# Dense batches: gate logits per quarter of the tokens, turned by VectorE; the attention sums and the next softmax at other steps

## The chip, the cores and the metric

The kernel runs on one core of one Trainium2 chip. The metric is the device time of one execution in microseconds, lower is better; the number to beat is the median of three runs of the kernel before, 1206.68 us (1205.55 to 1207.21).

## The reference

Eight batches of 512 tokens and 32 state rows go through a two-way attention; its 4608 rows go through a dense MLP with `h - tanh(h)`, and the result through a mixture of eight experts in which each row takes its best expert.

```python
scores = x @ state.T / 8;  a = softmax(scores, -1);   xread = a @ state
scores2 = state @ x.T / 8; a2 = softmax(scores2, -1); sread = a2 @ x
x = rows of concat([xread, sread])           # 4608 x 512
h = x @ w_in;  x2 = (h - tanh(h)) @ w_out    # d_ff 2048
logits = x2 @ w_gate                         # 8 experts
e = argmax(logits);  gate = softmax(logits)[e]
out = gate * (relu(x2 @ w1[e]) @ w2[e])
```

## The kernel before

One program for the five engines, synchronised by hand with semaphores. The work has two stages. The **dense stage** (the first 700 us or so) runs over 9 batches `t` of 16 steps `f` each, numbered through as `c = 16 t + f`. Batches 0 to 7 hold 512 tokens each; the last one (`t == B`, 256 columns) holds the state rows of all batches. The **expert stage** then walks over tiles of 128 tokens that are gathered by expert.

In each dense step TensorE (`block.tensor`, the loop over `c`) does three things in order: `first_product(c)`, six products of 512 columns that give `h` for 128 of the 2048 columns of d_ff; `second_product(c - 3)`, twelve products; and `side_work(c)`, whatever the neighbouring batches need. All products are issued by the helper `mm` in line 1177, so in the profile they are told apart by tile names: `ps<-A,G` is the first product, `ps<-g_hi,wout` and `ps<-g_lo,wout` the second, `ps<-win,sT` is `make_G`, `ps<-xr,sT` is `scores`, `ps<-xn,sp` is `sum_x`, `ps<-xx,wg` is `gate_logits`. The transposes have lines of their own: `turn_E2` 1197, `turn_sread` 1224, `turn_logits` 1241.

The other engines follow the same steps. ScalarE takes `tanh` of step `c` (`tanh_of`, lines 667 to 671), then `g_hi_of(c - 1)` (677), then the side copies of the step. VectorE takes `h_less_tanh(c)` (lines 1029, 1032, 1034; its last instruction releases `g_made`), then its side work. GpSimd makes `g_lo` (581) and two passes of the softmax, `shift` (506) and `normalize` (511). Two waits tie TensorE to them: `first_product(c)` waits until `g_made` has counted `c - 1` steps, that is until VectorE is done with step `c - 2`, since the bank of `h` is used in turn; and `second_product(c)` waits for `g_lo_made`.

Side work of batch `t` in the kernel before, on TensorE: step 0 turns the sums of the attention (`turn_sread`) and ranks the entries of batch `t - 2` (`ranks`); steps 1 to 3 make `G`; step 4 makes the gate logits of batch `t - 1`, as four products of 512 columns with 32 weights each, one per 128 of the 512 features, each into 32 partitions of its own of the bank P0; step 6 turns them with four transposes, after ScalarE copied them to SBUF (`logits_copy`, 681); steps 9, 12, 13 and 15 make the scores, the first part of `G`, the turned exponentials and the sums `sum_x` of batch `t + 1`. VectorE adds the four parts up in step 7 (`make_logits`, 958), chooses the best expert and counts in step 8 (`best_expert`, 971 to 983), and does the softmax of the next batch in steps 9 to 14. SyncE's queue, in order: rows of batch `t - 1` out (`store_rows`), columns of `x` of batch `t + 1` in (`load_xT`), which share the buffer `xr`.

Of the kernel before, what the change touches and what calls it, by code (L numbers as in the profile page):

```python
# [23 lines left out]
def attention_moe_kernel(nc, x_rows, x_cols, state_cols, w_in, w_out, w_gate, w_experts, out):  # L24
# [54 lines left out]
    TW = TABLE // P  # L79
    x2_dram = nc.dram_tensor("x2_rows", [TOK + 1, DM], F32).ap()  # L80
    table = nc.dram_tensor("expert_tokens", [TABLE, 2], I32).ap()

    with ExitStack() as ctx:
# [33 lines left out]
        a_back = xx[:, 0:1024]  # L117
# [9 lines left out]
        x2T_last = xr[:, 1024:2048].rearrange("p (k s) -> p k s", k=K)  # L127

# [10 lines left out]
        LT = [Araw[:, 2048 * ((t + 1) % 2):2048 * ((t + 1) % 2) + 512] for t in range(B + 1)]  # L139
        LT_last = sread_buf[:, 0:256]  # L140
# [24 lines left out]
        logits = sb("logits", [P, C, E], F32)  # L165
# [106 lines left out]
        LT_copied = sem("LT_copied")  # L272
        LT_turned = sem("LT_turned")
# [80 lines left out]
        def _(sp):  # L354
# [108 lines left out]
        def _(pool):  # L463
# [17 lines left out]
            nc.gpsimd.iota(token[:, 0:B * C].rearrange("p (b c) -> p b c", b=B), [[T, B], [P, C]],  # L481
                           base=0, channel_multiplier=1).then_inc(consts_made, 1)
            for j in range(P // NS):
                pool.wait_ge(consts_made, 9 + j)
                nc.gpsimd.iota(token[NS * j:NS * (j + 1), B * C:NT], [[T * (P // NS), NT - B * C]],
                               base=j * T + S, channel_multiplier=1).then_inc(consts_made, 1)
            pool.wait_ge(consts_made, 9 + P // NS)
# [68 lines left out]
            for c in range(FC * (B + 1)):  # L556
# [52 lines left out]
        def _(act):  # L609
# [69 lines left out]
            def logits_copy(t, to):  # L679
                act.wait_ge(logits_done, t + 1)  # L680
                nc.scalar.copy(to, P0[:, 0:to.shape[1]]).then_inc(LT_copied, 1)

# [68 lines left out]
            for h in range(2):  # L751
                act.wait_ge(first_back, h + 1)
                nc.scalar.copy(A_hi[0][:, h, :], a_back[:, 512 * h:512 * (h + 1)]).then_inc(first_A_hi, 1)
            chunk_hi_of(1)

            for c in range(FC * (B + 1)):
# [763 lines left out]
```

## Time and profile before

| | |
|---|---|
| three runs, median (lowest to highest) | 1206.68 us (1205.55 to 1207.21) |
| profiled execution, first to last instruction (span) | 1206.2 us |
| TensorE busy | 1161.8 us (96% of the span) |
| VectorE, ScalarE, GpSimd busy | 714.7, 655.3, 514.3 us |
| chain that ended last | 79% on TensorE, 10% on VectorE |
| mean granted clock of TensorE | 0.991 |

The profile is of one execution and gives it by its span; the runs are timed apart from it, without a profile. A busy TensorE is one with a product in flight; the products overlap, so what a step costs is read from the distance between the starts of its first product and the next step's. In the timeline a row merges instructions of one kind that follow each other, and the brackets at its end give idle time before it and what ended it.

### The profile page before, as it was taken

What the parts mean: (1) busy time and instruction counts of PE and PEld (TensorE: products, weight loads), DVE (VectorE), ACT (ScalarE), POOL (GpSimd) and SP (SyncE); (2) the same over time, 40 slices, a digit from 0 to 9 for tenths busy, and PEclk for the clock granted to TensorE, in tenths of its full rate; (3) what the DMA queues carried; (4) which work ended last, traced back from release to release, by engine and by line L of the source; (5) the groups of instructions that cost most, each with busy time, mean ns of one, the idle gap of its engine ahead of it and who ended that gap; (6) DMA issues with size and microseconds to landing.
All of it is one profiled execution on the core that took longest, in us unless ns stands there. A gap on an engine that the chain in (4) does not pass through costs nothing.

```text
span 1206.2 us, 19527 instructions
## 1 busy us (share of the span) xinstructions
PE 1161.8 (96%) x6326; PEld 912.9 (76%) x6327; DVE 714.7 (59%) x952; ACT 655.3 (54%) x1147; POOL 514.3 (43%) x378
## 2 busy tenths in 40 slices
PE   5899999999999999999999999999999999999995
PEld 4577777777777777777777778888888888878884
DVE  3887898888987888889775769000505141472300
ACT  2777676676775767767755653333333333333332
POOL 2353234334343343333424246444546464554543
PEclk8999999999999999999999999999999999999998
DMA  8211201212012111120001425111424242462110
GB/s 323 66 68 38 70 1 38 70 38 71 1 38 70 38 37 34 38 70 1 15 21 53 139 96 164 60 40 44 147 79 139 80 136 75 134 218 84 62 44 33
DMA packets 54397, 89.68 MB, mean 74 GB/s; under 512 B 16832, under 2 KB 34882, under 8 KB 53316
## 3 DMA queue, kind: packets, MB, share of 16 engines
q1 hardware_dynamic: 35140, 68.76, 17.7%
q0 software_dynamic: 7568, 20.03, 4.9%
q10 hardware_dynamic: 11632, 0.15, 0.5%
q8 instruction: 33, 0.54, 0.2%
q14 instruction: 24, 0.20, 0.1%
HBM read 70.21 MB, written 20.02 MB: 75 GB/s over the span
## 4 chain that ended last, share of the span: by engine, by line
PE 79%; DVE 10%; ACT 3%; POOL 2%; DMA 2%; issue 2%; SPq 0%; ACTq 0%; DVEq 0%; POOLq 0%
PE ps L1177 74%; DVE u L1032 3%; PE ps L1434 3%; DVE u L1034 1%; DVE u L1029 1%; PE ps L1250 1%; POOL g_lo L581 1%; POOL xx L506 1%; DMA wg<-in_w_gate 1%; ACT u L670 1%; ACT u L667 1%; DVE G L944 1%; PE ps L1197 1%; ACT big L671 1%; DVE r L885 1%
## 5 line engine op out<-in xcount | busy, mean ns | idle before, releaser
L1177 PE MATMUL ps<-W,A 128*128 (+1 forms) x1872 | 447.0, 394 | 1.8 <-ACT A L719 1.3
L1177 PEld LDWEIGHTS ps<-W,A 128*128 128x128 f32 x1872 | 345.5, 188 | 71.7 <-issue 2.8
L581 POOL TENSOR_TENSOR g_lo<-u,g_hi 128x512 fp32r<-128x512 f32 (+1 forms) x144 | 178.1, 1237 | 412.0 <-PE ps L1177 264.9
L1177 PE MATMUL ps<-g_hi,wout 128*128 128x512 f32 x1024 | 337.7, 391 | 0.0
L1177 PEld LDWEIGHTS ps<-g_hi,wout 128*128 128x128 f32 x1024 | 192.2, 188 | 40.9
L1177 PE MATMUL ps<-A,G 128*128 128x512 f32 x768 | 208.4, 407 | 15.3 <-DMA wg<-in_w_gate 8.5
L1032 DVE COPY_PREDICATED u<-big,th 128x512 f32<-128x512 uint8 (+1 forms) x144 | 204.6, 1421 | 21.4 <-DVE u L1029 12.2
L1177 PEld LDWEIGHTS ps<-A,G 128*128 128x128 f32 x768 | 139.4, 191 | 84.5 <-issue 40.5
L1177 PE MATMUL ps<-g_lo,wout 128*128 128x512 f32 x512 | 199.2, 389 | 0.0
L1018 DVE CAST W<-xn 128x1024 fp32r<-128x1024 f32 x28 | 21.5, 767 | 269.6 <-PE ps L1177 269.4
L667 ACT ACTIVATE u<-ps 128x512 f32<-128x512 f32 (+1 forms) x144 | 83.0, 576 | 147.3 <-PE ps L1177 116.2
L1029 DVE SCALAR_TENSOR_TENSOR u<-u,ps 128x512 f32<-128x512 f32 (+1 forms) x144 | 93.8, 651 | 97.4 <-ACT big L671 96.9
L713 ACT ACTIVATE th<-ps 128x1024 f32<-128x1024 f32 x39 | 40.0, 1027 | 136.1 <-PE ps L1177 136.1
L725 ACT ACTIVATE sread<-ps,put 128x512 f32<-128x512 f32 x39 | 26.9, 689 | 159.9 <-PE ps L1177 151.0
L1177 PEld LDWEIGHTS ps<-g_lo,wout 128*128 128x128 f32 x512 | 96.2, 188 | 20.5
L538 POOL TENSOR_TENSOR A<-xx,A 128x512 fp32r<-128x512 f32 x40 | 54.8, 1369 | 114.5 <-ACT xx L709 111.3
L543 POOL TENSOR_TENSOR A<-u,A 128x1024 fp32r<-128x1024 f32 x39 | 99.5, 2550 | 5.3 <-ACT u L720 4.5
L1034 DVE TENSOR_TENSOR u<-ps,u 128x512 f32<-128x512 f32 (+1 forms) x144 | 95.3, 662 | 4.9
L677 ACT CAST g_hi<-u 128x512 fp32r<-128x512 f32 (+1 forms) x144 | 87.5, 608 | 4.4 <-DVE u L1034 4.2
L670 ACT ACTIVATE u<-u 128x512 f32<-128x512 f32 (+1 forms) x144 | 88.0, 611 | 0.0
L532 POOL DMA_INDIRECT out_rows<-sread,put x39 | 46.5, 1194 | 94.4 <-ACT sread L725 90.0
L671 ACT ACTIVATE big<-ps 128x512 uint8<-128x512 f32 (+1 forms) x144 | 83.0, 577 | 0.0
(182 smaller groups left out, 1170.5 us busy)
## 6 DMA issues: line engine op xcount, KB each, us to landing
xn<-in_w_experts SPq DMA_DIRECT2D x32, 512.0 KB
xr<-in_x_cols SPq DMA_DIRECT2D x16, 512.0 KB, 4.0
xn<-in_x_rows SPq DMA_DIRECT2D x8, 1024.0 KB, 5.4
x_rows<-xr SPq DMA_DIRECT2D x32, 256.0 KB, 4.2
sp<-in_w_experts SPq DMA_DIRECT2D x16, 512.0 KB
xr<-in_w_experts SPq DMA_DIRECT2D x16, 512.0 KB
win<-in_w_in SPq DMA_DIRECT2D x4, 1024.0 KB, 12.6
Araw<-in_w_out SPq DMA_DIRECT2D x6, 512.0 KB, 4.4
```

Source lines behind the costliest of these rows:

```text
L532: nc.gpsimd.indirect_dma_start(out, bass.IndirectOffsetOnAxis(ap=put[:, 0:1], axis=0), y_rows, None, bounds_check=TOK - 1, oob_is_err=Fals ...
L538: nc.gpsimd.tensor_tensor(xe_lo.rearrange("p k s -> p (k s)"), xe_raw, xe_hi.rearrange("p k s -> p (k s)"), ALU.subtract).then_inc(xe_lo_m ...
L543: nc.gpsimd.tensor_tensor(he_lo.rearrange("p k s -> p (k s)"), h_raw, he_hi.rearrange("p k s -> p (k s)"), ALU.subtract).then_inc(he_lo_ma ...
L581: nc.gpsimd.tensor_tensor(g_lo[:, c % GR, 0:n], u[:, c % 2, 0:n], g_hi[:, c % GR, 0:n], ALU.subtract).then_inc(g_lo_made, 1)
L667: nc.scalar.activation(u[:, c % 2, 0:n], h, ACT.Tanh, scale=INNER).then_inc(v_made, 1)
L670: nc.scalar.activation(u[:, c % 2, 0:n], u[:, c % 2, 0:n], ACT.Square, scale=OUTER).then_inc(poly_made, 1)
L671: nc.scalar.activation(big[:, c % 2, 0:n], h, ACT.Square, scale=0.5 ** 0.5 / SMALL).then_inc(big_made, 1)
L677: nc.scalar.copy(g_hi[:, c % GR, 0:n], u[:, c % 2, 0:n]).then_inc(g_hi_made, 1)
L1029: nc.vector.scalar_tensor_tensor(uu, uu, 1.0, h, ALU.subtract, ALU.mult).then_inc(near_made, 1)
L1032: nc.vector.copy_predicated(uu, big[:, c % 2, 0:n], tt).then_inc(tanh_chosen, 1)
L1034: nc.vector.tensor_tensor(uu, h, uu, ALU.add).then_inc(g_made, 1)
L1177: return nc.tensor.matmul(o, l, r, start=start, stop=stop)
```

## The change

The gate logits of a batch are now made as sixteen products: for each 128 of the features, and for each quarter of the tokens, one of 128 columns (64 in the last batch), the quarter's logits complete in 32 partitions of the bank P1. VectorE turns these with one transposition in blocks of 32 by 32 to SBUF, and reads the logits there. ScalarE's copy, TensorE's four transposes and VectorE's sum over the parts are gone. `sum_x` stands behind the gate logits in step 4 of its own batch, `turn_sread` in step 5; the scores move to step 8 and the first part of `G` to step 11, and with them ScalarE's, VectorE's and GpSimd's passes of the softmax, each one step ahead, except `copy_E2`, which is one later. `best_expert` is split: its first six instructions run at step 6, the counting (`count_seen`) at step 7. The weights turned back (`a_back`) lie in `xr`, so that `turn_back` no longer waits for `turn_E2`. SyncE loads the rows of `x` behind the columns. The table of token numbers is filled for the new order of the tokens, by eight short instructions of GpSimd at the start where five stood.

```diff
@@ sync, batches 1 to 7
                 if t + 1 < B:
-                    sp.wait_ge(sums_done, t + 1)
-                    load_x(t + 1)
                     sp.wait_ge(G_done, NB * t)
                     load_state(t + 1)
                 store_rows(t - 1)
                 if t + 1 < B:
                     sp.wait_ge(x2_stored, ROWS_16 * t)
                     load_xT(t + 1)
+                    sp.wait_ge(sums_done, t + 1)
+                    load_x(t + 1)
@@ gpsimd
-                    if f == 10:
+                    if f == 9:
                         shift(t + 1)
-                    if f == 12:
+                    if f == 11:
                         normalize(t + 1)
@@ scalar
-                    if f == 0:
-                        if t > 0:
-                            sread_copy(t)
-                    elif f < NB:
+                    if 1 <= f < NB:
                         make_G_hi(t, f)
-                if t > 0:
-                    if f == 5:
-                        logits_copy(t - 1, LT[t])
-                    if f == 9:
-                        gate_exp(t - 1, C)
+                    if t > 0 and f == 4:
+                        divide_sums(t)
+                    if t > 0 and f == 6:
+                        sread_copy(t)
+                if t > 0 and f == 8:
+                    gate_exp(t - 1, C)
...
-                    if f == 9:
+                    if f == 8:
                         copy_scores(t + 1)
+                    elif f == 9:
+                        exp_states(t + 1)
                     elif f == 10:
-                        exp_states(t + 1)
+                        exp_tokens(t + 1)
                     elif f == 11:
-                        exp_tokens(t + 1)
-                    elif f == 12:
                         make_G_hi(t + 1, 0)
                     elif f == 13:
+                        make_A_hi(t + 1)
+                    elif f == 14:
                         copy_E2(t + 1)
-                    elif f == 14:
-                        make_A_hi(t + 1)
-                    elif f == 15:
-                        divide_sums(t + 1)
...
-            logits_copy(B, LT_last)
@@ vector
             def turn_back(b):
                 dve.wait_ge(a_ready, b)
-                dve.wait_ge(E2_turned, b + 1)
                 nc.vector.transpose(a_back, a).then_inc(a_back_made, 1)
...
-            def make_logits(tp, bank, n):
-
-                dve.wait_ge(LT_turned, tp + 1)
-                v = bank[:, 0:n * P].rearrange("p (t k e) -> p t e k", t=n, k=K)
-                nc.vector.tensor_reduce(logits[:, 0:n, :], v[:, :, 0:E, :], AX.X, ALU.add).then_inc(logits_made, 1)
+            def make_logits(tp, n):
+
+                dve.wait_ge(logits_done, tp + 1)
+                nc.vector.transpose(logits[tp][:, 0:n * NS], P1[:, 0:n * NS]).then_inc(logits_made, 1)
...
                 link(5, nc.vector.tensor_tensor(Oh, Sc, over_e(top), ALU.is_equal))
+
+            def count_seen(tp, n):
+
+                def link(i, ins):
+                    ins.then_inc(route_step, 1)
+                    dve.wait_ge(route_step, RL * tp + i)
 
                 link(6, nc.vector.tensor_copy(seen[:, 0, :], seen[:, C, :]))
...
+                    if f == 5:
+                        make_logits(t - 1, C)
+                    if f == 6:
+                        best_expert(t - 1, C)
                     if f == 7:
-                        make_logits(t - 1, P1, C)
-                    if f == 8:
-                        best_expert(t - 1, C)
+                        count_seen(t - 1, C)
...
-                    if f == 9:
+                    if f == 8:
                         max_states(t + 1)
+                    elif f == 9:
+                        max_tokens(t + 1)
                     elif f == 10:
-                        max_tokens(t + 1)
+                        sum_states(t + 1)
                     elif f == 11:
-                        sum_states(t + 1)
-                    elif f == 12:
                         make_G_lo(t + 1, 0)
                         sum_tokens(t + 1)
+                    elif f == 12:
+                        turn_back(t + 1)
                     elif f == 13:
-                        turn_back(t + 1)
-                    elif f == 14:
                         make_A_lo(t + 1)
@@ tensor
                 v = x2T if t < B else x2T_last
+                n = width(t) // (P // Q)
                 for k in range(K):
-                    last = mm(P0[NS * k:NS * (k + 1), 0:width(t)], wg[:, int(t == B), k, :], v[:, k, :], True, True)
+                    for q in range(P // Q):
+                        last = mm(P1[Q * q:Q * (q + 1), 0:n], wg[:, int(t == B), k, :], v[:, k, n * q:n * (q + 1)],
+                                  k == 0, k == K - 1)
                 last.then_inc(logits_done, 1)
-
-            def turn_logits(t, of, n):
-                pe.wait_ge(LT_copied, t + 1)
-                for i in range(n):
-                    last = nc.tensor.transpose(P1[:, P * i:P * (i + 1)], of[:, P * i:P * (i + 1)], ident[:])
-                last.then_inc(LT_turned, 1)
...
-                if f == 0:
-                    if 0 < t < B:
-                        turn_sread(t)
-                    if 2 <= t < B:
-                        ranks(t - 2, C)
-                elif f < NB and t < B:
+                if f == 0 and 2 <= t < B:
+                    pe.wait_ge(a2T_copied, t + 1)
+                    ranks(t - 2, C)
+                if 1 <= f < NB and t < B:
                     if f == 1:
                         if t > 0:
-                            pe.wait_ge(sread_copied, t + 1)
+                            pe.wait_ge(a2T_copied, t + 1)
...
                             pe.wait_ge(G_lo_made, NB * (t + 1))
+                            gate_logits(t - 1)
+                            sum_x(t)
                         else:
                             pe.wait_ge(ranks_read, t - 1)
                             pe.wait_ge(logits_made, t - 1)
-                        gate_logits(t - 1)
-                    elif f == 6:
-                        turn_logits(t - 1, LT[t], C)
+                            gate_logits(t - 1)
+                    elif f == 5 and t < B:
+                        turn_sread(t)
...
                 if t == EARLY and f == 9:
+                    pe.wait_ge(sread_copied, B)
                     pe.wait_ge(onehot_made, EARLY)
                     mm(P0[:, 0:E], ones[:], seen[:, C, :], True, True).then_inc(early_counts_done, 1)
...
-                    if f == 9:
-                        if t == 0:
-                            pe.wait_ge(sread_copied, 1)
-                        else:
+                    if f == 8:
+                        pe.wait_ge(sread_copied, t + 1)
+                        if t > 0:
                             pe.wait_ge(logits_made, t)
                         scores(t + 1)
-                    elif f == 12:
+                    elif f == 11:
                         pe.wait_ge(ST_copied, t + 2)
                         make_G(t + 1, 0)
                     elif f == 13:
                         turn_E2(t + 1)
-                    elif f == 15:
-                        sum_x(t + 1)
```

TensorE around step 4 of batch 1, before (a row names line, operation, output and inputs, the partitions and columns of the output, and what it waits for; `xx` and `wg` are the tokens' columns and the gate's weights):

```order
L1177 MATMUL ps<-g_lo,wout 128x512
L1177 MATMUL ps<-g_hi,wout 128x512
L1177 MATMUL ps<-xx,wg 32x512 [waits y_copied,G_lo_made]
L1177 MATMUL ps<-xx,wg 32x512 x3
L1177 MATMUL ps<-A,G 128x512 [waits g_made]
L1177 MATMUL ps<-A,G 128x512 x5
```

The same place now (`xn` and `sp` are the rows of `x` and the turned weights of the sums):

```order
L1175 MATMUL ps<-g_hi,wout 128x512
L1175 MATMUL ps<-xx,wg 32x128 [waits y_copied,G_lo_made]
L1175 MATMUL ps<-xx,wg 32x128 x15
L1175 MATMUL ps<-xn,sp 32x64 [waits a2T_copied,x_loaded]
L1175 MATMUL ps<-xn,sp 32x64 x31
L1175 MATMUL ps<-A,G 128x512 [waits g_made]
L1175 MATMUL ps<-A,G 128x512 x5
```

The gate's four wide products became sixteen narrow ones, and the 32 products of `sum_x`, which stood by themselves at the end of step 15 of the batch before, follow them without another product between.

VectorE between two `h_less_tanh` in step 8 of batch 1, before:

```order
L1034 TENSOR_TENSOR u<-ps,u 128x512 [waits tanh_chosen]
L971 TENSOR_REDUCE top<-logits 128x4 [waits logits_made]
L972 TENSOR_TENSOR exl<-logits,top 128x32 [waits route_step]
L973 TENSOR_TENSOR score<-logits,top 128x32
L974 TENSOR_TENSOR score<-score,rank_e 128x32 [waits route_step]
L975 TENSOR_REDUCE top<-score 128x4 [waits route_step]
L976 TENSOR_TENSOR onehot<-score,top 128x32 [waits route_step]
L978 COPY seen<-seen 128x8 [waits route_step]
L980 TENSOR_TENSOR seen<-seen,onehot 128x8 [waits route_step] x3
L983 TENSOR_TENSOR seen<-seen,onehot 128x8 [waits route_step]
L1029 SCALAR_TENSOR_TENSOR u<-u,ps 128x512 [waits poly_made,big_made]
```

VectorE from step 6 to step 7 of a batch now:

```order
L963 TENSOR_TENSOR score<-score,rank_e 128x32 [waits route_step]
L964 TENSOR_REDUCE top<-score 128x4 [waits route_step]
L965 TENSOR_TENSOR onehot<-score,top 128x32 [waits route_step]
L1024 SCALAR_TENSOR_TENSOR u<-u,ps 128x512 [waits poly_made,big_made,route_step]
L1027 COPY_PREDICATED u<-big,th 128x512 [waits near_made]
L1029 TENSOR_TENSOR u<-ps,u 128x512 [waits tanh_chosen]
L973 COPY seen<-seen 128x8
L975 TENSOR_TENSOR seen<-seen,onehot 128x8 [waits route_step] x3
L978 TENSOR_TENSOR seen<-seen,onehot 128x8 [waits route_step]
```

The chain of eleven small instructions that stood in one piece in step 8 now has an `h_less_tanh` in its middle, and lies two steps and one step earlier.

## Rows read from the trace of the kernel before

**Rows 1.** The page: the span, and busy time by engine.

```profile
span 1206.2 us, 19527 instructions
PE 1161.8 (96%) x6326; PEld 912.9 (76%) x6327; DVE 714.7 (59%) x952; ACT 655.3 (54%) x1147; POOL 514.3 (43%) x378
```

**Rows 2.** Waits of TensorE: releaser, us in total, times, longest.

```profile
PE ps L1177 <- DVE u L1034: 7.6, 11, 1.3
PE ps L1197 <- DVE G L944: 4.5, 7, 0.7
...
PE ps L1177 <- DVE seen L983: 1.8, 1, 1.8
```

**Rows 3.** Timeline of TensorE, batch 3, steps 4 to 8: start, length.

```profile
280.56 1.65 PE L1177 MATMUL ps<-A,G 128*128 128x512 f32 x6
...
284.88 1.07 PE L1177 MATMUL ps<-xx,wg 128*32 128x512 f32 x8
285.88 1.66 PE L1177 MATMUL ps<-A,G 128*128 128x512 f32 x6
...
290.10 1.52 PE L1177 MATMUL ps<-A,G 128*128 128x512 f32 x6
...
294.19 0.60 PE L1241 MATMUL ps<-ident,Araw 128*128 128x128 f32 x4
294.54 1.64 PE L1177 MATMUL ps<-A,G 128*128 128x512 f32 x6
...
298.75 1.52 PE L1177 MATMUL ps<-A,G 128*128 128x512 f32 x6
```

**Rows 4.** The same, batch 3 steps 9 to 14, and the start of batch 4.

```profile
302.83 1.52 PE L1177 MATMUL ps<-A,G 128*128 128x512 f32 x6
...
308.02 1.65 PE L1177 MATMUL ps<-A,G 128*128 128x512 f32 x6
...
312.25 1.52 PE L1177 MATMUL ps<-A,G 128*128 128x512 f32 x6
...
317.02 1.67 PE L1177 MATMUL ps<-A,G 128*128 128x512 f32 x6 [0.52 <-DVE u L1034]
...
322.38 1.65 PE L1177 MATMUL ps<-A,G 128*128 128x512 f32 x6
...
327.39 1.06 PE L1197 MATMUL ps<-ident,xx 128*128 128x128 f32 x8 [0.62 <-DVE G L944]
328.21 1.63 PE L1177 MATMUL ps<-A,G 128*128 128x512 f32 x6
...
336.59 1.10 PE L1177 MATMUL ps<-xn,sp 128*32 128x64 f32 x64
337.62 1.65 PE L1177 MATMUL ps<-A,G 128*128 128x512 f32 x6
```

**Rows 5.** Groups of TensorE by form, `sum_x`: count, busy us, mean ns.

```profile
L1177 PE MATMUL ps<-xn,sp 128*32 128x64 f32 x512 | 8.8, 220 | 0.0
```

**Rows 6.** The tile `sp`, its weight loads: ns least, median, most.

```profile
L1177 PEld LDWEIGHTS ps<-xn,sp x512: 106/110/110, 55.8 to 570.9; 128*32 128x32 f32 x171
```

**Rows 7.** Timeline of VectorE, batch 3, steps 8 and 11.

```profile
305.61 0.17 DVE L971 TENSOR_REDUCE top<-logits 128x4 f32<-128x32 f32 x1
...
307.02 1.69 DVE L980 TENSOR_TENSOR seen<-seen,onehot 128x8 f32<-128x8 f32 x3
308.75 0.17 DVE L983 TENSOR_TENSOR seen<-seen,onehot 128x8 f32<-128x8 f32 x1
...
321.28 0.69 DVE L1034 TENSOR_TENSOR u<-ps,u 128x512 f32<-128x512 f32 x1
```

**Rows 8.** Timeline of GpSimd, `shift` in step 10.

```profile
313.70 1.92 POOL L506 TENSOR_TENSOR xx<-xx,m 128x1024 f32<-128x1024 f32 x1
```

**Rows 9.** Timeline of ScalarE, `exp_states` in step 10.

```profile
315.65 1.06 ACT L644 ACTIVATE xx<-xx 128x1024 f32<-128x1024 f32 x1 [3.34 <-POOL xx L506]
```

**Rows 10.** Timeline of SyncE's queue, `load_xT` in batch 3.

```profile
295.29 0.83 SPq L363 DMA_DIRECT2D xr<-in_x_cols  x2
```

**Rows 11.** The page, DMA issues: `load_xT`, KB each, us to landing.

```profile
xr<-in_x_cols SPq DMA_DIRECT2D x16, 512.0 KB, 4.0
```

More of the change, by code:

```diff
@@ L79, in attention_moe_kernel @@
     TW = TABLE // P
+    CONSTS = 8 + 2 * (P // Q)
     x2_dram = nc.dram_tensor("x2_rows", [TOK + 1, DM], F32).ap()
@@ L116, in attention_moe_kernel @@
         E2 = xx[:, 0:1024].rearrange("p (g s) -> p g s", g=2)
-        a_back = xx[:, 0:1024]
+        first_a_back = xx[:, 0:1024]
         a = xx[:, 1024:2048]
@@ L127, in attention_moe_kernel @@
         x2T_last = xr[:, 1024:2048].rearrange("p (k s) -> p k s", k=K)
+        a_back = xr[:, 0:1024]
         sp1 = sb("sp1", [P, 1024], F32)
@@ L137, in attention_moe_kernel @@
         xg = [Araw[:, 3072:3584], Araw[:, 3584:4096]]
-        LT = [Araw[:, 2048 * ((t + 1) % 2):2048 * ((t + 1) % 2) + 512] for t in range(B + 1)]
-        LT_last = sread_buf[:, 0:256]
+        logits = [Araw[:, 2048 * (t % 2):2048 * (t % 2) + C * NS] for t in range(B)] + [sread_buf[:, 0:C * NS]]
         y_rows = sread_buf[:, 512:1024]
@@ L480, in _ @@
             nc.gpsimd.iota(region[:], [[TOK, E]], base=0, channel_multiplier=0, **fl).then_inc(consts_made, 1)
[L481 to L487, printed above, removed]
+            for j in range(P // Q):
+                pool.wait_ge(consts_made, 8 + 2 * j)
+                nc.gpsimd.iota(token[Q * j:Q * (j + 1), 0:B * C].rearrange("p (b c) -> p b c", b=B), [[T, B], [Q, C]],
+                               base=P * j, channel_multiplier=1).then_inc(consts_made, 1)
+                pool.wait_ge(consts_made, 9 + 2 * j)
+                nc.gpsimd.iota(token[Q * j:Q * (j + 1), B * C:NT], [[T, NT - B * C]],
+                               base=(NT - B * C) * j * T + S, channel_multiplier=1).then_inc(consts_made, 1)
+            pool.wait_ge(consts_made, CONSTS)
             pool.wait_ge(blank_made, 2)
@@ L677, in g_hi_of @@
                 nc.scalar.copy(g_hi[:, c % GR, 0:n], u[:, c % 2, 0:n]).then_inc(g_hi_made, 1)
-            def logits_copy(t, to):
-                act.wait_ge(logits_done, t + 1)
-                nc.scalar.copy(to, P0[:, 0:to.shape[1]]).then_inc(LT_copied, 1)
             def y_copies(t):
@@ L752, in _ @@
                 act.wait_ge(first_back, h + 1)
-                nc.scalar.copy(A_hi[0][:, h, :], a_back[:, 512 * h:512 * (h + 1)]).then_inc(first_A_hi, 1)
+                nc.scalar.copy(A_hi[0][:, h, :], first_a_back[:, 512 * h:512 * (h + 1)]).then_inc(first_A_hi, 1)
             chunk_hi_of(1)
@@ L928, in first_softmax @@
                     link(nc.vector.tensor_tensor(a3, a3, sm.unsqueeze(2).to_broadcast(half), ALU.mult))
-                    nc.vector.transpose(a_back[:, 512 * h:512 * (h + 1)], a[:, 512 * h:512 * (h + 1)]).then_inc(first_back, 1)
+                    nc.vector.transpose(first_a_back[:, 512 * h:512 * (h + 1)], a[:, 512 * h:512 * (h + 1)]).then_inc(first_back, 1)
                 for h in range(2):
                     dve.wait_ge(first_A_hi, h + 1)
-                    last = nc.vector.tensor_tensor(A_lo[0][:, h, :], a_back[:, 512 * h:512 * (h + 1)], A_hi[0][:, h, :],
+                    last = nc.vector.tensor_tensor(A_lo[0][:, h, :], first_a_back[:, 512 * h:512 * (h + 1)], A_hi[0][:, h, :],
                                                    ALU.subtract)
@@ L967, in over_e @@
                     return v[:, 0:n].unsqueeze(2).to_broadcast([P, n, E])
-                L, Sc, Oh = logits[:, 0:n, :], score[:, 0:n, :], onehot[:, 0:n, :]
+                L = logits[tp][:, 0:n * NS].rearrange("p (t e) -> p t e", e=NS)[:, :, 0:E]
+                Sc, Oh = score[:, 0:n, :], onehot[:, 0:n, :]
                 dve.wait_ge(logits_made, tp + 1)
@@ L1067, in _ @@
             first_softmax()
-            dve.wait_ge(consts_made, 9 + P // NS)
+            dve.wait_ge(consts_made, CONSTS)
             for c in range(FC * (B + 1)):
@@ L1113, in _ @@
             nc.vector.tensor_copy(x2T_last[:, :, P:2 * P], P1.rearrange("p (k s) -> p k s", k=K)).then_inc(last_T_dve, 1)
-            make_logits(B, P1, SR // P)
+            make_logits(B, SR // P)
             best_expert(B, SR // P)
+            count_seen(B, SR // P)
             place_entries(B, SR // P)
```

4 lines of the change are left out of this document (removed).

## The prediction

> **What bounds the kernel now.** I read the page first: TensorE is busy for 1161.8 of the 1206.2 us, VectorE for 59% and ScalarE for 54% [rows 1]. So an edit counts by the TensorE time it takes away, or by TensorE waits that it ends or starts. The view of TensorE's waits names three that the change touches: 7.6 us in 11 places for `g_made` (VectorE line 1034), 4.5 us in 7 places before `turn_E2` for `G_lo` (line 944), 1.8 us once for the counts of line 983 [rows 2]. Then I read the timeline of one batch. A step is the distance from one start of `ps<-A,G` to the next. Step 8 of batch 3 has no side work and takes 302.83 - 298.75 = 4.08 us [rows 3, 4]; that is the bare step, and what a step takes beyond it is the price of side work or of a wait. A step behind a block of side work is dearer as well: step 7 is bare but takes 298.75 - 294.54 = 4.21, 0.13 more [rows 3]. The dense stage has 8 such batches, 7 of which prepare a next one; the expert stage is not touched. All that follows is summed against the span of the profiled execution, 1206.2; I have no other time of that execution, and the median of the runs lies 0.5 above it, which I add at the end.
>
> **The change, part by part.**
>
> *The four transposes go.* Step 6 takes 294.54 - 290.10 = 4.44, 0.36 over the bare step, and step 7 behind it 0.13 [rows 3]: 0.49 per batch. They come 8 times; two more go at the end of the dense stage, which I put at half, 0.2: **-4.1 us**. ScalarE's copy and VectorE's sum over parts lie beside products and are worth nothing by themselves; the transposition that takes their place is a small operation of VectorE in step 5, where only `h_less_tanh` stands, so it costs nothing either.
>
> *The gate's new form.* The old block runs from 284.88 to the next first product at 285.88, 1.00 us [rows 3]. Sixteen products of 128 columns stream as many columns as four of 512, but load weights four times as often. No row shows this form. The nearest is `sum_x`: the same 32 columns of weights into the same four groups of 32 partitions, products of 64 columns, 64 instructions and 64 loads a batch, and from 336.59 to 337.62 it takes 1.03 us [rows 4]. The new gate lies between the two in the number of loads and in width: +0 to +0.03 us, times 8, at most 0.2. Below nothing it can't go, since the columns are the same. I take 0.
>
> The Trainium skill ("TensorE: Matmul & The Clock Gate", Packing small matmuls) says that a weight load overlaps products in flight only where the row group differs; all of the gate's loads use the same full rows, so by that rule none would hide. By the trace they do: 512 products of `sum_x` are busy for 8.8 us in all [rows 5], while their 512 loads of 110 ns [rows 6] would take 56 us one by one. By the rule instead of the row the whole would come to 1213.5, the slower rival below.
>
> *`sum_x` beside the gate.* The gate's step takes 285.88 - 280.56 = 5.32, 1.24 over the bare step, for a block of 1.00 [rows 3]: a block pays some 0.24 for going in and out of it. Two blocks in one step pay it once. `turn_sread` now stands alone in step 5, apart from the ranks, and hides in the way out of the block before it, so little of this is given back: 0.04. So 0.2 for each of 7 batches: **-1.4**. At best the drain of the gate's last products hides under `sum_x` too (-2.5), at worst nothing is gained.
>
> *The wait of `turn_E2`.* Before, `G`'s first part was made in step 12 and `turn_E2` in step 13 waited 0.62 us for VectorE's `G_lo` [rows 4]. Now it is made in step 11 and `turn_E2` stays in 13, so `G_lo` has a whole step (4.2 us) more against a lateness of at most 0.7: the wait goes in all 7 places, **-4.5** [rows 2]. Next late there is nothing: ScalarE's `exp_tokens` is a step earlier as well.
>
> *The counts in batch 7.* TensorE waited in step 9 for counts that VectorE made in step 8; now they are made in step 7: **-1.8** [rows 2]. The next wait on that path, for VectorE in steps 12 and 13 of this batch, comes from `choose_order`, which is as long as before; it stays.
>
> *The wait for `g_made`.* This one changes its cause. In batch 3, step 11 takes 317.02 - 312.25 = 4.77 [rows 4], 0.69 over the bare step, since VectorE was late from step 8 on: `best_expert` held it from 305.61 to 308.92 [rows 7], and `max_states` came on top. Now 1.2 us of that lies in step 6 and the counting in step 7, where VectorE has been on time, so by `max_states` it is only about half a microsecond late. But a second chain ends close behind: first product of step 10 at 308.02, `shift` on GpSimd from 313.70 to 315.62, `exp_states` on ScalarE from 315.65, which holds up `tanh` of step 11, so that `g_made` of step 11 came at 321.28 + 0.69 = 321.97 [rows 4, 7, 8, 9], **13.95 us** after the start. TensorE wanted it at 322.38, 14.36 after [rows 4], and 0.69 of those were the first wait. The change moves this chain one step ahead whole, to begin with step 9. There TensorE's next three steps are one behind the scores (312.25 - 308.02 = 4.23), a bare one (4.08) and one with `G` alone (as that with the scores, 308.02 - 302.83 = 5.19): 13.50 [rows 4]. So TensorE stands before step 12 for 13.95 - 13.50, with the release some 0.5 us, and the step after a stall runs 0.16 longer (12 took 322.38 - 317.02 = 5.36 against 5.19): 0.66 now, against 0.69 + 0.17 in batch 3. Seven of the 11 places of [rows 2] are these; read in the same way as the one of batch 3, they sum to 5.8 us, 7.0 with the slow restart. The new ones are 7 x 0.66 = 4.6: **-2.4**. Ends: -7.0 where no new stall comes, +4.6 where each batch stalls a microsecond longer than worked out.
>
> *Queues moved past.* SyncE's `load_xT` is issued 295.29 - 280.56 = 14.7 us after step 4 begins [rows 3, 10] and lands 4.0 later [rows 11]. The scores in step 8 now come 4.2 us into that step, after steps of about 6.35, 4.24, 4.21 and 4.08: 23.1 us after step 4 began, so 4.4 us are left. `load_x` goes behind it and has nearly a batch. ScalarE's `divide_sums` in step 4 waits for `sum_x` about 2 us; behind it in the queue is `tanh` of step 5, whose product is later still. GpSimd's three more small instructions at the start end long before their reader. All nothing.
>
> **Sum.** -4.1 - 1.4 - 4.5 - 1.8 - 2.4 = -14.2: 1206.2 - 14.2 = 1192.0, and 0.5 to the median: **1192.5 us**.
>
> **The rivals.**
>
> *No new stall.* If ScalarE or GpSimd get `exp_states` done half a microsecond sooner (VectorE is earlier at `m1`, and was close to `shift`'s start), the 4.6 us go too: 1187.9. Against it: `shift` followed `g_lo` on GpSimd, not VectorE.
>
> *A worse stall.* The three small additions of the counting took 1.69 us where 0.6 would do [rows 7]; if they are as slow in step 7 and `max_states` and the softmax follow late into shorter steps, each batch stalls by a microsecond more: 1192.5 + 7 = 1199.5. For it: steps 9 to 12 now hold one block of side work less, so TensorE forgives less there.
>
> *The time comes back as waits.* If ScalarE, GpSimd and VectorE pace a batch and not TensorE, stalls of 14.2 / 7 = 2 us a batch appear somewhere: 1206.7, no change. Against it: they are busy for 43 to 59% of the span, and TensorE's waits were short.
>
> *Weight loads that don't hide* (slower). Place: the gate in step 4. 32 loads where 8 stood, 24 more of 0.11 us [rows 6], each in the open: 2.6 us a gate, 8 gates, 21 us: 1192.5 + 21 = 1213.5. It decides from 14.2 / 8 = 1.8 us a gate, that is from 17 of the 24 in the open. Against it: `sum_x`, with twice as many loads in 1.03 us [rows 4]. The rule of the Trainium skill cited above would have it so.
>
> **How the numbers follow.** The forecast has a chance of 0.60, no new stall 0.14, a worse stall 0.15, time that comes back 0.06 (half of it ending slightly slower), loads in the open 0.05. The range takes in the first three with the bounds of the gate and of `sum_x`: 1187.5 to 1199.5. About 0.2%, 2.4 us, is what can be told from no change here. Faster 0.89; same 0.04; slower 0.07.
>
> **What would show it.** In the profile after: no line 1241 transposes in the dense stage; gate and `sum_x` in one stretch of about 2.0 us; no wait before `turn_E2`; no wait for the counts in batch 7; a wait for `g_made` before step 12 instead of before the old one, some 0.5 us in each of 7 batches; batches some 1.6 us shorter. I am wrong if the gate's block takes over 1.2 us, if TensorE waits more than 6 us for VectorE in batches 0 to 6, or if a wait for `xr`, for ScalarE's `sreadN` or for `E2` appears.

## The result, and the profile after

The change makes the kernel faster: **1196.12 us** median of four runs (1194.62 to 1199.27) against 1206.26 for the kernel before on the same chip, ratio **0.9906 [0.9891, 0.9921]**. The forecast was 1192.5 in a range of 1187.5 to 1199.5. The profiled execution took 1194.62 us by its own time and 1192.9 by its span.

The page after, the span and busy time by engine, as in [rows 1]:

```profile
span 1192.9 us, 19892 instructions
PE 1153.9 (97%) x6508; PEld 917.2 (77%) x6509; DVE 706.9 (59%) x952; ACT 648.6 (54%) x1138; POOL 517.6 (43%) x381
```

TensorE's busy time fell by 7.9 us and the span by 13.3, so more than a third of what the span lost is time in which TensorE stood still before. The view of TensorE's waits shows which (releaser: us in total, times, longest), beside [rows 2]:

```profile
PE ps L1175 <- DVE u L1029: 8.0, 10, 1.0
```

The waits before `turn_E2` (4.5 us) and for the counts (1.8 us) are gone from this list. The wait for `g_made` is not smaller: 8.0 us where 7.6 stood. The timeline of TensorE in batch 3 shows where, steps 4 to 9 first (start, length; the same stretch as [rows 3] and the start of [rows 4]):

```profile
274.68 1.65 PE L1175 MATMUL ps<-A,G 128*128 128x512 f32 x6
...
279.00 1.08 PE L1175 MATMUL ps<-xx,wg 128*32 128x128 f32 x32
279.90 1.08 PE L1175 MATMUL ps<-xn,sp 128*32 128x64 f32 x64
280.90 1.65 PE L1175 MATMUL ps<-A,G 128*128 128x512 f32 x6
...
285.14 1.63 PE L1175 MATMUL ps<-A,G 128*128 128x512 f32 x6
...
289.35 1.52 PE L1175 MATMUL ps<-A,G 128*128 128x512 f32 x6
...
293.43 1.52 PE L1175 MATMUL ps<-A,G 128*128 128x512 f32 x6
...
298.62 1.65 PE L1175 MATMUL ps<-A,G 128*128 128x512 f32 x6
```

Steps 6 and 7 now take 4.21 and 4.08 (285.14 to 289.35 to 293.43); they took 4.44 and 4.21 with the transposes [rows 3]. The gate and `sum_x` stand in one stretch from 279.00 to 280.90, and step 4 takes 6.22. Then steps 10 to 14 of the same batch:

```profile
302.85 1.52 PE L1175 MATMUL ps<-A,G 128*128 128x512 f32 x6
...
306.93 1.52 PE L1175 MATMUL ps<-A,G 128*128 128x512 f32 x6
...
313.07 1.65 PE L1175 MATMUL ps<-A,G 128*128 128x512 f32 x6 [0.87 <-DVE u L1029]
...
317.28 1.58 PE L1175 MATMUL ps<-A,G 128*128 128x512 f32 x6
...
321.44 1.04 PE L1195 MATMUL ps<-ident,xx 128*128 128x128 f32 x8
322.24 1.64 PE L1175 MATMUL ps<-A,G 128*128 128x512 f32 x6
```

`turn_E2` starts without a wait (the row of L1195) and step 13 takes 4.96 instead of 5.83 [rows 4]. Before step 12 TensorE stands for 0.87 us; step 11 takes 6.14 where a step with `G` took 5.19. The same bracket, 0.87 or 0.88, stands in each of the seven batches that prepare a next one. All in all the thirteen steps from step 4 of batch 3 to the end of step 0 of batch 4 take 60.28 us where they took 61.76: this batch is 1.48 us shorter, and the mean of batches 2 to 6 is 76.26 us against 77.80, 1.54 shorter.

By stretches: from the first product of batch 0 to the start of the last step but one of the dense stage 656.6 us against 671.3, that is 14.7 less. Behind that point lie 509.9 us against 508.1, that is 1.7 more, though no instruction there was meant to change (last section). The medians of the timed runs fell by less than the spans of these two executions, by 10.1 us; the paragraph "From the span to the time" comes back to it.

### The profile page after: what moved, and what is told of

The parts are those of the page before. It is cut to its first block, busy times and chain, and to the rows that moved or that the text cites. A ratio compares the mean times of both kernels' runs of the same rounds, so it can differ in the third digit from the quotient of the medians.

```text
span 1192.9 us, 19892 instructions
## 1 busy us (share of the span) xinstructions
PE 1153.9 (97%) x6508; PEld 917.2 (77%) x6509; DVE 706.9 (59%) x952; ACT 648.6 (54%) x1138; POOL 517.6 (43%) x381
## 4 chain that ended last, share of the span: by engine, by line
PE 87%; DVE 3%; DMA 2%; POOL 2%; ACT 2%; issue 2%; SPq 1%; ACTq 0%; DVEq 0%; POOLq 0%
PE ps L1175 82%; PE ps L1427 3%; DVE u L1027 1%; PE ps L1245 1%; POOL xx L505 1%; DMA wg<-in_w_gate 1%; POOL g_lo L580 1%; DVE u L1029 1%; DVE u L1024 1%; PE ps L1195 1%; DMA Araw<-x_rows,take 1%; ACT u L669 1%; ACT u L666 0%; SPq L376 0%; ACT big L670 0%
## 5 line engine op out<-in xcount | busy, mean ns | idle before, releaser
L1027 DVE COPY_PREDICATED u<-big,th 128x512 f32<-128x512 uint8 (+1 forms) x144 | 203.0, 1410 | 21.5 <-DVE u L1024 13.6
```

What stands on the lines that cost most here:

```text
L1027: nc.vector.copy_predicated(uu, big[:, c % 2, 0:n], tt).then_inc(tanh_chosen, 1)
```

## Experiments

Six runs follow, five of them with a kernel of their own. The first four of the list below ran on one chip beside 18 runs of the kernel before (median 1207.22), the other two on a second chip beside one run of it (1207.17). The three kernels with a single run have no interval; there the steps of the trace are the evidence. The question was what had become of each term, and above all why the stall before step 12 is 0.9 us and not the 0.5 that the prediction worked out.

**The change again.**

> The changed kernel once more, to have it beside the others. Dense stage as in its profile: a stall before step 12 of some 0.9 us in each of 7 batches, one of 1.0 per tile pass nowhere. If the scatter of its four times (1194.6 to 1199.3) belongs to the expert stage, this trace has the same step lengths in the dense stage, and differs behind it; if it belongs to the stall before step 12, the stall is longer in the slower execution. Span 1193 to 1197.5.

Measured: 1197.62 us (1194.13 to 1199.55, six runs), ratio 0.9914 [0.9898, 0.993]. The batch (mean of batches 2 to 6) takes 76.27 us against 76.26 in the first profile, and the stalls are the same to 0.03 us in batches 1 to 6. The result stands. The profiled execution is 2.9 us longer than the first one: 0.4 before the first product, 1.3 in the dense stage, nearly all of it in steps 2 and 3 of batch 0, and 1.2 behind it (last section).

**`exp_states` one step later.** If ScalarE, waiting for `shift`, is what makes TensorE stall, then ScalarE must only wait later.

```diff
-                    elif f == 9:
-                        exp_states(t + 1)
                     elif f == 10:
+                        exp_states(t + 1)
                         exp_tokens(t + 1)
```

> The changed kernel with ScalarE's exp_states in step 10, ahead of exp_tokens, where it stood at the end of step 9. Theory: ScalarE's wait for GpSimd's shift (3.8 us in the row before exp_states) holds up the tanh of step 10, and so g_made of step 10, and so TensorE before step 12; with tanh ahead of that wait the stall of 0.94 us and the slow restart of 0.15 go in 7 batches: 7.6 us, span about 1185.3 where the changed kernel had 1192.9. Rival: VectorE sets the pace of steps 9 to 12 whatever ScalarE does, so the stall moves to step 11 or 13 and less than 3 us go: 1190 or more.

Measured: **1188.95 us** (1187.55 to 1190.31), ratio **0.9847 [0.9834, 0.9859]** against the kernel before, on the chip on which the change had 0.9914. It beats both kernels. The waits of TensorE in this kernel:

```profile
PE ps L1174 <- DVE u L1028: 3.3, 5, 1.2
```

Of the ten stalls of this kind five are left: three in batch 0, where the stage begins (1.21, 0.96 and 0.16), and the two in batch 7 that come from `choose_order` (0.54 and 0.39). So six of the seven stalls before step 12 are gone; the seventh, the 0.96 in batch 0, stays. There VectorE still splits `wout` (lines 938 and 940, 3.9 us between 77.35 and 81.31) in front of `max_tokens`, and its `h_less_tanh` comes late for that. The timeline of the engines that make the chain, in batch 3 again, TensorE first:

```profile
305.56 1.52 PE L1174 MATMUL ps<-A,G 128*128 128x512 f32 x6
...
310.76 1.65 PE L1174 MATMUL ps<-A,G 128*128 128x512 f32 x6
```

GpSimd:

```profile
302.93 2.39 POOL L505 TENSOR_TENSOR xx<-xx,m 128x1024 f32<-128x1024 f32 x1
```

ScalarE:

```profile
305.55 1.08 ACT L643 ACTIVATE xx<-xx 128x1024 f32<-128x1024 f32 x1
```

Step 11 takes 310.76 - 305.56 = 5.20, a step with `G` and no stall. `shift` is as slow as in the changed kernel (2.39), but it ends at 305.32, before ScalarE comes to `exp_states`, so nobody waits. A batch takes 75.27 us, 0.99 less than in the changed kernel, and the dense stage is 5.5 us shorter than in its first profile, not the 7.6 that were expected for seven stalls. That ScalarE's wait for `shift` caused the stall is shown for batches 1 to 6.

**The gate's new form alone**: the kernel before, with only the sixteen narrow products (each is two instructions in the profile, hence x32), VectorE's transposition and the changed numbering of the tokens; every other piece of work stays at its old step.

```diff
                 for k in range(K):
-                    last = mm(P0[NS * k:NS * (k + 1), 0:width(t)], wg[:, int(t == B), k, :], v[:, k, :], True, True)
+                    for q in range(P // Q):
+                        last = mm(P1[Q * q:Q * (q + 1), 0:n], wg[:, int(t == B), k, :], v[:, k, n * q:n * (q + 1)],
+                                  k == 0, k == K - 1)
...
-                    elif f == 6:
-                        turn_logits(t - 1, LT[t], C)
```

> The kernel before with the new gate alone: quarters of the tokens, VectorE's transposition, the new order of the tokens, no copy by ScalarE, no four transposes; every other operation in the step it had. Theory: it is worth the transposes and no more, 8 times 0.49 us and some 0.2 at the end, and the waits for G_lo (4.5 us), for the counts (1.8) and for g_made (7.6) stay: span about 1202.1 against 1206.2. Rival: the sixteen products cost more than the four, or the weight loads show: 1204 or more. Beside it: an expert tile took 12.25 us before and 12.29 in the changed kernel; if the new order of the tokens does that, it is 12.29 here too.

Measured: 1205.01 us (1202.1 to 1207.0, ten runs), ratio 0.9978 [0.9969, 0.9987]. TensorE in steps 4 to 8 of batch 3:

```profile
280.97 1.65 PE L1168 MATMUL ps<-A,G 128*128 128x512 f32 x6
...
285.29 1.08 PE L1168 MATMUL ps<-xx,wg 128*32 128x128 f32 x32
286.30 1.65 PE L1168 MATMUL ps<-A,G 128*128 128x512 f32 x6
...
290.51 1.52 PE L1168 MATMUL ps<-A,G 128*128 128x512 f32 x6
...
294.59 1.52 PE L1168 MATMUL ps<-A,G 128*128 128x512 f32 x6
...
298.67 1.52 PE L1168 MATMUL ps<-A,G 128*128 128x512 f32 x6
```

Step 4 takes 5.33 against 5.32 [rows 3], so the narrow products cost what the wide ones did: 1.01 us a block against 1.00. Steps 6 and 7 are bare, 4.08 each: the transposes were worth 0.49 a batch, as forecast. Seven batches by 0.49 are 3.4 us, but the median fell by 2.2, and in the profiled execution (1206.5 us, among the slowest of the ten) the dense stage is only 0.9 us shorter. There most of the rest went to the clock. The view by stretches (length, then busy us and instructions of TensorE's products and loads, VectorE, ScalarE and GpSimd, then the granted clock; the last two are of DMA) around the wait for the counts reads

```profile
614.00:618.00 4.00, 2.04 (x10) 1.36 (x8) 3.67 (x13) 2.20 (x6) 1.26 (x1) 1.00 0.00 0
618.00:621.50 3.50, 3.50 (x10) 2.83 (x11) 1.93 (x3) 0.20 (x1) 0.00 (x0) 0.51 0.00 0
```

TensorE stood for 1.96 us before 617.95 and then ran 3.5 us at the lower of its two levels, 1.2 GHz; the two steps with the wait and behind it took 12.25 us together, where the kernel before, with a wait of 1.77 us and no such drop, took 10.46. Step 3 of batch 0 took 7.28 us where the kernel before took 5.85, 1.43 longer, with a granted clock of 0.54 between 41.5 and 44.9 us against 0.95 there. Together these are 3.2 us. Whether the other nine runs lost as much can't be told from their times.

**`sum_x` apart from the gate**: the changed kernel with `sum_x` in step 5 by itself, its readers one step later each.

```diff
                             gate_logits(t - 1)
-                            sum_x(t)
...
                     elif f == 5 and t < B:
+                        sum_x(t)
+                    elif f == 6 and t < B:
                         turn_sread(t)
...
-                    if t > 0 and f == 4:
+                    if t > 0 and f == 5:
                         divide_sums(t)
-                    if t > 0 and f == 6:
+                    if t > 0 and f == 7:
                         sread_copy(t)
```

> The changed kernel with sum_x one step behind the gate logits (step 5; the division by ScalarE in step 5, turn_sread in 6, sread_copy in 7). Theory: two blocks in one step share the way in and out, so apart they cost 0.3 us more in each of 7 batches: span about 1195 where the changed kernel had 1192.9, steps 4 and 5 together 0.3 longer. Rival: nothing is shared, the two steps together take the same, 1192.9.

Measured: 1197.88 us, one run, beside 1207.22. TensorE in steps 4 to 7 of batch 3:

```profile
280.85 1.65 PE L1175 MATMUL ps<-A,G 128*128 128x512 f32 x6
...
285.16 1.10 PE L1175 MATMUL ps<-xn,sp 128*32 128x64 f32 x64
286.19 1.65 PE L1175 MATMUL ps<-A,G 128*128 128x512 f32 x6
...
294.64 1.52 PE L1175 MATMUL ps<-A,G 128*128 128x512 f32 x6
```

With the step from 275.52 to 280.85 the four take 294.64 - 275.52 = 19.12; in the changed kernel they take 293.43 - 274.68 = 18.75. Standing together is worth 0.37 us a batch, 2.6 over seven, and the dense stage is longer by 2.5 (659.1 against 656.6).

**`max_tokens` in step 8**: VectorE's second maximum right behind the first, so that VectorE comes to its `copy_predicated` only when `shift` has begun, as in the kernel before, and the reduction no longer lies beside `shift`.

```diff
                         max_states(t + 1)
-                    elif f == 9:
-                        max_tokens(t + 1)
+                        max_tokens(t + 1)
```

> The changed kernel with VectorE's max_tokens in step 8, behind max_states, where it stood in step 9. GpSimd's shift took 1.92 us in each batch before and 2.38 in the changed kernel, where VectorE's max_tokens (a reduction of 1024 columns of SBUF) runs beside it. Theory: that neighbour makes shift slow; with copy_predicated beside it again, as before, shift is back at 1.9, exp_states and the stall before step 12 come 0.46 us sooner, and VectorE, 1.4 us later into step 9, makes a stall of about 0.6 before step 11 instead; in all 1 to 2 us less than the changed kernel's dense stage. Rival: shift is slow for where it now lies or for the data, then it stays at 2.38 and the two stalls add up: 4 us more.

Measured: 1191.94 us, one run, beside 1207.17. GpSimd's `shift`:

```profile
303.87 1.92 POOL L505 TENSOR_TENSOR xx<-xx,m 128x1024 f32<-128x1024 f32 x1
```

VectorE beside it:

```profile
304.68 1.73 DVE L1027 COPY_PREDICATED u<-big,th 128x512 f32<-128x512 uint8 x1 [0.15 <-DVE u L1024]
```

TensorE:

```profile
307.19 1.66 PE L1174 MATMUL ps<-A,G 128*128 128x512 f32 x6 [0.52 <-DVE u L1029]
```

`shift` is back at 1.92 (1915 to 1925 ns in all seven places) and the stall before step 12 is gone. In its place TensorE stands 0.52 before step 11, because VectorE is a reduction later with `h_less_tanh` of step 9. A batch takes 76.10 us, 0.16 less than in the changed kernel, and the dense stage is 1.2 shorter. The number that was expected came, but this run does not single out the reduction as the cause, since it moved the `copy_predicated` too; the next section settles which of the two it was.

**The transposes put back**: the changed kernel with four transposes of `ident` into P1 in step 7 of batches 1 to 7; nothing reads their result.

```diff
+                    elif f == 7 and t < B:
+                        pe.wait_ge(logits_made, t)
+                        for i in range(C):
+                            nc.tensor.transpose(P1[:, P * i:P * (i + 1)], ident[:], ident[:])
```

> The changed kernel with four transposes of 128 columns put back into step 7 of batches 1 to 7, of the identity into the bank P1, whose result nobody reads. Theory: they cost what they were forecast to be worth, 0.36 us in their step and 0.13 in the next, 0.49 in each of 7 batches, 3.4 us in the dense stage, and start no wait. Rival: part of that price is hidden by the stall before step 12 that comes after them, since TensorE would stand there shorter; then the sum of step 7 and the stall grows by less than 0.49.

Measured: 1196.61 us, one run, beside 1207.17. TensorE from step 7 to 9 of batch 3:

```profile
290.40 1.52 PE L1175 MATMUL ps<-A,G 128*128 128x512 f32 x6
...
294.84 1.63 PE L1175 MATMUL ps<-A,G 128*128 128x512 f32 x6
...
300.16 1.65 PE L1175 MATMUL ps<-A,G 128*128 128x512 f32 x6
```

Step 7 takes 4.44 and step 8 takes 5.32, in the changed kernel 4.08 and 5.19: the transposes cost 0.49. The stall before step 12 is unchanged (0.88), so those 0.49 us are not forgiven by a wait behind them. The dense stage is longer by 3.3 us, near 7 x 0.49. The time of this one run is not longer than the changed kernel's medians because the part behind the dense stage happened to take 508.4 us, where the changed kernel's two profiles had 509.9 and 511.1.

## Why the prediction was right, and where it was off

The direction and nearly every place came out as the prediction had them. The dense stage got 14.7 us shorter where the sum said 14.2, but that the two are so close is partly luck, since single terms were off in both directions. Taken from the step lengths of the two profiles, step by step over all batches, they come to -3.9 - 2.2 - 5.5 - 2.0 - 0.3, with -1.0 that was not forecast and +0.2 in the first steps of batch 0: -14.7.

**The transposes** (-4.1): 0.49 a batch, shown by taking them out alone and by putting them back, 3.4 in seven batches; step 6 of the last batch got another 0.45 shorter where they went, 3.9 in all. What the two at the end of the stage were worth was not read. Right.

**The gate's new form** (0 to +0.2): 0.01 us a gate in the kernel that changes it alone. The slower rival, weight loads that don't hide, is dead: 32 products and 32 loads of 110 ns (3.5 us one by one) run in a block of 1.08 us. By the rule of the Trainium skill ("TensorE: Matmul & The Clock Gate", Packing small matmuls) none of these loads should overlap, as they all use the same rows; here too the trace disagrees with it. Its weight loads in the eight batches, ns least, median, most:

```profile
L1175 PEld LDWEIGHTS ps<-xx,wg x256: 106/110/110, 126.5 to 653.8; 128*32 128x32 f32 x128
```

**`sum_x` beside the gate** (-1.4): **-2.2**, near the end that the prediction had called the best. In each of seven batches step 15 is 1.12 shorter and step 0, without `turn_sread`, 0.24; step 4 is 0.90 longer (6.22 - 5.32), and `turn_sread` by itself costs 0.15 in steps 5 and 6, where the prediction gave back 0.04: 0.31 net. Set against the kernel that has the two blocks in separate steps, standing together is worth 0.37 a batch. The prediction had put the shared way in and out of a block at 0.24; that the rest is the drain of the gate's last products fits the 0.90 (by itself `sum_x` took 1.03 [rows 4]), but was not tried apart.

**The wait of `turn_E2`** (-4.5): gone in all seven places. In batch 3 step 13 is 0.87 shorter, more than the wait of 0.62; but step 12, which now stands alone behind `G`'s block, has the 0.13 that the step behind a block costs. Over the seven places that is 6.5 against 1.0: net -5.5. The term counted the wait alone.

**The counts in batch 7** (-1.8): that step went from 6.26 to 4.22 us, -2.0. Right.

**The wait for `g_made`** (-2.4): **the term that was mis-sized.** The prediction moved the chain from step 10 to step 9 with the lengths that its parts had: 13.95 from the first product to VectorE's result, against 13.50 at which TensorE wants it. In the changed kernel TensorE wants it at the same 13.50 (4.23 + 4.08 + 5.19 after 298.62), but it came at 312.32 + 0.69 = 313.01, **14.39** after. GpSimd, after:

```profile
304.30 2.38 POOL L505 TENSOR_TENSOR xx<-xx,m 128x1024 f32<-128x1024 f32 x1
```

VectorE beside and behind it:

```profile
303.58 1.35 DVE L1027 COPY_PREDICATED u<-big,th 128x512 f32<-128x512 uint8 x1 [0.15 <-DVE u L1024]
...
305.58 1.21 DVE L845 TENSOR_REDUCE m<-sp 128x2 f32<-128x1024 f32 x1
...
309.78 0.69 DVE L1024 SCALAR_TENSOR_TENSOR u<-u,ps 128x512 f32<-128x512 f32 x1 [2.79 <-ACT big L670]
...
312.32 0.69 DVE L1029 TENSOR_TENSOR u<-ps,u 128x512 f32<-128x512 f32 x1
```

ScalarE between them:

```profile
306.71 1.06 ACT L643 ACTIVATE xx<-xx 128x1024 f32<-128x1024 f32 x1 [3.80 <-POOL xx L505]
307.68 0.58 ACT L666 ACTIVATE u<-ps 128x512 f32<-128x512 f32 x1
```

The chain is the one that was named, link by link, and only `shift` is longer: 2.38 instead of 1.92 [rows 8], 0.46 us, and the chain is 0.44 longer. What made it longer is the order in which `shift` and VectorE's `copy_predicated` begin. Now the `copy_predicated` has begun 0.72 us ahead of `shift` (303.58) and still runs, because VectorE is earlier there. In the kernel before it began 0.58 us behind `shift` (313.70 [rows 8]), and was itself the longer one:

```profile
314.28 1.96 DVE L1032 COPY_PREDICATED u<-big,th 128x512 f32<-128x512 uint8 x1 [0.15 <-DVE u L1029]
```

The reduction `max_tokens` that now lies beside `shift` is not needed for it. `normalize`, GpSimd's other pass of this size, was long in the kernel before too, in all seven places, behind a `copy_predicated` that had begun and without a reduction beside it. VectorE and GpSimd in step 12 of batch 3, before:

```profile
324.40 0.99 DVE L1032 COPY_PREDICATED u<-big,th 128x512 f32<-128x512 uint8 x1 [0.15 <-DVE u L1029]
324.73 2.40 POOL L511 TENSOR_TENSOR xx<-xx,r 128x1024 f32<-128x1024 f32 x1
```

In the eight traces these two passes stand 112 times: in the 91 places where a `copy_predicated` is running when they begin they take 2.37 to 2.41, in the other 21 they take 1.92 or 1.93. In the version with `max_tokens` in step 8 the `copy_predicated` began 0.81 behind `shift` (304.68 after 303.87), and `shift` took 1.92.

The slow restart of 0.16 that the forecast added did not come: step 12 takes 4.21, what a step behind a block takes anyway. So the stall costs 0.95 a batch and not 0.66, 6.6 in the seven places. The old ones, read place by place, were 6.9 (the 7.0 of the prediction scaled batch 3's restart): **-0.3 where -2.4 was forecast**. The prediction carried a duration over to a place where another instruction of VectorE had already begun, 2.1 us in all.

**Not forecast: the last batch.** A stall there ended too. In the kernel before, TensorE waited before step 11 of the last batch:

```profile
683.73 1.89 PE L1177 MATMUL ps<-sread,win 128*128 128x256 f32 x8
...
687.73 1.99 PE L1177 MATMUL ps<-sread,win 128*128 128x256 f32 x8 [0.75 <-DVE u L1034]
```

After, the same steps:

```profile
669.72 1.89 PE L1175 MATMUL ps<-sread,win 128*128 128x256 f32 x8
...
672.83 1.89 PE L1175 MATMUL ps<-sread,win 128*128 128x256 f32 x8
```

4.00 us became 3.11, and the step behind it is 0.12 shorter: 1.0 that the prediction had no term for, though the wait is one of the eleven of [rows 2]. By VectorE's timeline `best_expert` in one piece held it there from 682.54 to 685.17, and a pass over `W` until 686.31. That the split ended the stall is read from the timelines; the split was not tried by itself, but with the new gate alone the wait of 0.75 stays.

**From the span to the time.** The forecast put the time 0.5 above the span, the distance of the span to the median of other runs. Every execution whose own time is known has it 1.7 to 1.8 above its span. Of the 3.6 us between 1192.5 and the median, 0.9 are the span (1192.9 for 1192.0), 1.2 this, and 1.5 that the profiled execution was the fastest of the four. None of the ten runs of the changed kernel reached 1192.5; the lowest took 1194.13. The sum was taken from a profile whose execution, by the same 1.7 to 1.8, must have taken some 1208 us (an estimate), more than any of the four timed runs of the kernel before. So the medians fell by only 10.1 us (9.6 when the change ran again) where the sum said 14.2. The range holds the result, but the forecast lay 3.6 too low; the part behind the dense stage, which differs by some 3 us among the eight profiles (508 to 511), was not in the sum.

Of the rivals, "no new stall" (1187.9) is near where the version with `exp_states` one step later ended, 1188.95. That does not bear out its price: the stall was put at 4.6 us and costs 6.6. It reckoned that an earlier VectorE might bring `exp_states` forward; an earlier VectorE made `shift` longer. "A worse stall" was nearer to the truth than the prediction thought: the stall is worse by 0.3 us a batch, from GpSimd and not from the counting. Its three additions, 1.69 us before [rows 7], take 0.57 in step 7. "Time comes back as waits" fell: a batch kept 1.5 us. (The chance given for slower, 0.07, should have been 0.08 by the rivals' own chances, 0.05 and half of 0.06.) One of the prediction's own signs of error did appear, over 6 us of waiting for VectorE (6.1 in the seven places with the stall, some 7 with batch 0's start), and it pointed to this term.

## What to carry to other kernels

A chain of small waits across engines that is within half a microsecond of what TensorE forgives has to be re-timed with the neighbours it will have, not those it had: here an elementwise pass on GpSimd became a quarter longer (1.92 to 2.38 us) when VectorE's `copy_predicated` came to begin ahead of it. When work is moved a step earlier, look for the in-order engine that will now reach a wait before its input is ready; here the cure was to leave ScalarE's `exp_states` at its old step, which was worth 5.5 to 6.8 us of the dense stage, by the first and the second profile of the change, and some 8 by the ratios. And two blocks of narrow products that break the stream of full ones were 0.37 us a batch cheaper next to each other.

## What the runs showed of the hardware that was not expected

- GpSimd's `tensor_tensor` passes and VectorE's `copy_predicated` over 128x512 lengthen each other, and the one that begins second pays. In the dense stages of all eight traces (50 to 620 us) a `copy_predicated` that begins while no such pass runs takes 0.74 to 0.76 us (20 places); one that begins during a pass ends 0.58 to 0.64 us behind the end of that pass (933 of 933 places), so it takes up to 1.97 us. The other way round, `shift` and `normalize` take 1.92 or 1.93 us, and 2.37 to 2.41 where a `copy_predicated` is already running. What a pass then takes longer goes with what is left of the `copy_predicated`, not with the `tensor_tensor` of 0.69 us that follows it in all these places: in the kernel before one `g_lo` took 1.67 instead of 1.29 with 0.55 us of it left, another 1.75 with 0.65 left. This is read from the traces; no kernel was run for it alone, and what in the two instructions makes them wait for each other was not tried.
- The expert stage runs at one of two paces, from its fourth or fifth tile to the end, single tiles apart, whatever the kernel. Two starts of the same transposes four tiles apart, in the kernel before:

```profile
804.82 1.03 PE L1434 MATMUL ps<-ident,th 128*128 128x128 f32 x8
...
853.83 1.03 PE L1434 MATMUL ps<-ident,th 128*128 128x128 f32 x8
```

  and after:

```profile
803.46 1.03 PE L1427 MATMUL ps<-ident,th 128*128 128x128 f32 x8
...
852.63 1.03 PE L1427 MATMUL ps<-ident,th 128*128 128x128 f32 x8
```

  That is 12.25 and 12.29 us a tile, some 1.5 us over the stage. The change itself in its second profile had 12.25, the version with `exp_states` later 12.29, and the one with the new gate and order of the tokens alone 12.25, so neither code nor the order of the tokens sets it. What does stays open. The pace is not all that differs behind the dense stage: one tile of the kernel before took 13.76, where TensorE waited 0.54 for gathered rows, and the change lost 1.2 us in its second and third tiles and 0.6 from the start of the last one on; its second profile, at the faster pace, took 511.1 us there, with 13.6 us for each of these two tiles.
- In the first batch the granted clock, after the waits for the first data, stays low for shorter or longer. Between 41.5 and 44.9 us it was 0.89 in the first profile of the change and 0.50 (the lower level, 1.2 GHz) in the second:

```profile
41.50:44.90 3.40, 3.40 (x9) 2.62 (x9) 3.11 (x4) 2.57 (x5) 1.99 (x1) 0.50 0.00 0
```

  Steps 2 and 3 of batch 0 took 12.41 and 13.63 us in these two, so this is worth about 1 us per execution. With the paces and the first tiles of the expert stage it makes up part of the 5 us by which runs of the same kernel differ.
